# Two-head attention pairs, spatial MLP and channel MLP: the inverse of the sums turned on TensorE, the bits made by GpSimd

**Trace summary.** How to read it: one execution, slowest core, us unless ns; L and a number is a source line. 1 busy time by engine, 2 the same in 40 slices (tenths; PEclk the granted TensorE clock), 3 DMA queues, 4 the chain that set the end, 5 groups by cost and what they waited for, 6 DMA issues and landing times.

```text
span 740.8 us, 11692 instructions
## 1 busy us (share of the span) xinstructions
PE 662.4 (89%) x3548; PEld 590.4 (80%) x3548; DVE 466.2 (63%) x878; ACT 320.1 (43%) x675; POOL 361.7 (49%) x340
## 2 busy tenths in 40 slices
PE   6998778777878799793999999799999989999997
PEld 2897568677767698693988999689899868999886
DVE  5998476566657696182546648855556698555544
ACT  2886466555656586141124424252332432233310
POOL 2867467563735360169100103465666775556630
PEclk9999899988988899896999999999999999999999
DMA  4867676656666632143100001111112105111102
GB/s 147 258 129 155 126 147 127 147 124 126 123 132 122 114 71 54 33 155 105 58 1 0 1 1 58 57 58 58 57 58 104 67 15 185 58 57 57 58 0 86
DMA packets 42206, 64.60 MB, mean 87 GB/s; under 512 B 17112, under 2 KB 26744, under 8 KB 42168
## 3 DMA queue, kind: packets, MB, share of 16 engines
q1 hardware_dynamic: 40504, 58.62, 31.9%
q0 software_dynamic: 1344, 5.51, 2.5%
q10 hardware_dynamic: 320, 0.01, 0.0%
HBM read 48.63 MB, written 4.67 MB: 72 GB/s over the span
## 4 chain that ended last, share of the span: by engine, by line
PE 54%; DMA 24%; POOL 5%; SPq 5%; issue 5%; DVE 4%; ACT 1%; DVEq 0%; POOLq 0%; ACTq 0%
PE bank L711 16%; PE bank L713 16%; PE bank L712 16%; DMA rden_rows<-rden 11%; DMA bit_rows<-bits 7%; DMA lesser<-OT 3%; DMA qk_raw<-kkT 3%; PE bank L756 2%; POOL WspL L535 1%; SPq L394 1%; PE bank L770 1%; PE bank L730 1%; PE bank L731 1%; POOL Qs L535 1%; PE bank L772 1%
## 5 line engine op out<-in xcount | busy, mean ns | idle before, releaser
L1265 DVE TENSOR_SCALAR_CACHE_REDUCE negated<-bank 128x768 bf16<-128x768 f32 x96 | 91.8, 956 | 47.5 <-PE bank L731 43.8
L1041 ACT ACTIVATE PTh<-bank 128x384 fp32r<-128x384 f32 x192 | 85.8, 492 | 74.7 <-PE bank L756 70.1
L1280 DVE SCALAR_TENSOR_TENSOR PTl<-bank,PTh 128x384 fp32r<-128x384 f32 x192 | 98.5, 551 | 10.0 <-ACT PTh L1041 8.0
L1046 ACT ACTIVATE Pe<-bank,neg_max 128x768 f32<-128x768 f32 x96 | 87.0, 906 | 14.1 <-DVE negated L1265 13.9
L756 PE MATMUL bank<-cst,Pe 128*128 128x128 f32 x576 | 88.1, 290 | 3.0 <-DVE PTl L1280 2.9
L711 PE MATMUL bank<-BH,W1H 128*128 128x384 f32 x224 | 77.0, 344 | 7.6 <-DVE U4s L1416 3.4
L756 PEld LDWEIGHTS bank<-cst,Pe 128*128 128x128 f32 x576 | 71.1, 148 | 14.5 <-DVE PTl L1280 4.6
L770 PE MATMUL bank<-PTh,Vs 128*128 128x384 f32 x186 | 76.2, 410 | 2.2 <-ACT OT L1054 2.2
L711 PE MATMUL bank<-W2H,Hh 128*128 128x512 f32 x192 | 75.9, 395 | 1.6 <-DVE Hl L1422 1.0
L713 PE MATMUL bank<-BH,W1L 128*128 128x384 f32 x224 | 76.4, 341 | 0.0
L712 PE MATMUL bank<-BL,W1H 128*128 128x384 f32 x224 | 76.4, 341 | 0.0
(11 more groups left out here) (156 smaller groups left out, 1518.2 us busy)
## 6 DMA issues: line engine op xcount, KB each, us to landing
w_pair<-w_ch SPq DMA_DIRECT2D x16, 1024.0 KB, 4.9
q_raw<-qqT SPq DMA_DIRECT2D x16, 384.0 KB, 5.2
k_raw<-kkT SPq DMA_DIRECT2D x16, 384.0 KB, 5.9
v_raw<-v SPq DMA_DIRECT2D x16, 192.0 KB
Xun<-OT SPq DMA_DIRECT2D x32, 96.0 KB, 5.6
Rden<-rden_rows SPq DMA_DIRECT2D x16, 192.0 KB, 4.7
out<-Y SPq DMA_DIRECT2D x12, 256.0 KB, 2.0
qk_raw<-qqT SPq DMA_DIRECT2D x15, 192.0 KB, 6.0
```

The costliest lines, as they stand in the source:

```text
L1041: nc.scalar.activation(dst, src, ACT.Copy).then_inc(done, 1)
L1046: nc.scalar.activation(Pe[n % 2][:, :].rearrange("p (c n) -> p c n", c=2), bank[:, 2 * (n % 2):2 * (n % 2) + 2, 0:C], ACT.Exp, bias=neg_ma ...
L1265: nc.vector.tensor_scalar(halves(negated[:, :]), bank[:, 2 * (n % 2):2 * (n % 2) + 2, 0:C], -SCALE, NO_MATCH, ALU.mult, ALU.min, accum_out ...
L1280: nc.vector.scalar_tensor_tensor(out=PTl[m][part], in0=pt(n, j).rearrange("p (k q) -> p k q", k=HC), scalar=EVERY_KEY, in1=f32(PTh[m][part ...
```

**Starting point.**

| what | value |
|---|---|
| median of 3 runs | 740.04 us |
| profiled execution, its own time | 742.94 us |
| its span | 740.8 us |
| TensorE matmul busy | 662.4 us (89%) |
| VectorE, ScalarE, GpSimd busy | 466.2, 320.1, 361.7 us |
| chain that ended last, by engine | PE 54%, DMA 24%, POOL 5%, SPq 5% |
| of that chain, `rden_rows<-rden` | 11% |
| of that chain, `bit_rows<-bits` | 7% |
| 50 to 290 us: TensorE's hash waits for `qk_raw` | 33.3 us in 10 waits |
| copies of the sums (one a head, 16) | start from 33.4 to 295.4 us |

**Computes.**

```python
q_bits = einsum("bhsd,dk->bhsk", q, proj) > 0          # 6 planes; k_bits likewise
mask = (q_bits @ 2**arange(6))[:, :, :, None] == (k_bits @ 2**arange(6))[:, :, None, :]
scores = where(mask, q @ k.T / 8, -1e9)
attn = exp(scores - scores.max(-1))
x = (attn / (attn.sum(-1) + 1e-9)) @ v                 # 2 x 768 x 512
h = relu(x @ w_in); u, vv = split(h)                   # 512 each
gated = u * (w_spatial @ layernorm(vv) + b_spatial)
x = gated @ w_out
out = x + relu((layernorm(x) * g_ln) @ w_ch1) @ w_ch2  # hidden 2048
```

**Patch.** The inverse of the sums is taken on VectorE two tiles earlier in the head (tile 3 of six instead of tile 5), turned by TensorE from 128x6 to 6x128 into the free end of the hash bank, copied by ScalarE to `turned` and stored in six rows of 128 values. The queue asks for the stored inverse (`rden_to_all`) after the loads and the store of the bits instead of ahead of them. The bits: ScalarE copies the hash bank to `signs`, GpSimd makes the bits from it, after it has split the next head and done its piece or pair; TensorE's next hash waits for ScalarE's copy. Pairs are completed in even heads from 6 on and pieces of weights split in odd ones, and at the end pairs and denominators alternate. At the start GpSimd makes all four splits of the first head (VectorE and ScalarE made some of them), two planes are loaded instead of four and the others negated from them, and the load of head 2 waits for more of the first work.

The diff, without the declarations of semaphores:

```diff
         Rden.append(put("Rden1", [P, S], F32))
+        signs = [put(f"signs{s}", [P, W], F32) for s in range(2)]
         sum_copy = [put(f"sum_copy{s}", [P, T], F32) for s in range(2)]
         den_part, den, rden = (put(n, [P, T], F32) for n in ("den_part", "den", "rden"))
+        turned = put("turned", [T, P], F32)
         end_b = cursor[0]
...
         PT_BANKS = (4, 5)
-        HASH_BANK = 7
+        HASH_BANK, TURNED = 7, slice(C, C + P)
         FIRST_BITS = 2 * QUAD
...
             sp.sem_inc(scores_ready, SCORES_START)
-            for start in (hash_mm, bits_made):
+            for start in (hash_mm, bits_made, hash_copied, rden_turned, rden_copied):
                 sp.sem_inc(start, 1)
...
-                sp.wait_ge(rden_done, hh + 1)
-                sp.dma_start(rden_rows[hh, :].rearrange("(t p) -> p t", t=T), rden[:, :],
-                             allow_slow_non_contiguous=True).then_inc(rden_out, 16)
+                sp.wait_ge(rden_copied, hh + 2)
+                sp.dma_start(rden_rows[hh, :].rearrange("(t p) -> t p", t=T), turned[:, :]).then_inc(rden_out, 16)
...
                     move(h - 1, 0)
-                if h > 1:
-                    rden_to_all(h - 2)
                 if h + 3 < HEADS:
...
                     load_qk(h + 3)
+                if h > 1:
+                    rden_to_all(h - 2)
                 if h > 0:
...
             sp.wait_ge(head_split, 4)
+            sp.wait_ge(q2_in[0], 16)
+            sp.wait_ge(first_hash, 2)
             load_head(2, 0)
...
-            def split_qk(hh, s, first=False):
+            def split_qk(hh, s):
...
                 hi_of(Qs[s][:, :], q_raw[s][:, :], head_split)
-                if first:
-
-                    pool.wait_ge(first_split, 4)
-                    pool.sem_inc(head_split, 3)
-                else:
-                    pool.wait_ge(k_in[s], 16 * (hh // 2 + 1))
-                    hi_of(KH[s][:, :], k_raw[s][:, :], head_split)
-                    pool.wait_ge(head_split, n + 2)
-                    lo_of(Qs[s][D:P, :], q_raw[s][D:P, :], Qs[s][D:P, :], head_split)
-                    pool.wait_ge(head_split, n + 3)
-                    lo_of(KL[s][0:D, :], k_raw[s][0:D, :], KH[s][0:D, :], head_split)
+                pool.wait_ge(k_in[s], 16 * (hh // 2 + 1))
+                hi_of(KH[s][:, :], k_raw[s][:, :], head_split)
+                pool.wait_ge(head_split, n + 2)
+                lo_of(Qs[s][D:P, :], q_raw[s][D:P, :], Qs[s][D:P, :], head_split)
+                pool.wait_ge(head_split, n + 3)
+                lo_of(KL[s][0:D, :], k_raw[s][0:D, :], KH[s][0:D, :], head_split)
                 pool.wait_ge(head_split, n + 4)
+
+            def make_bits(hh, s):
+
+                pool.wait_ge(hash_copied, hh + 1)
+                if hh >= 3:
+                    pool.wait_ge(bits_out[s], 16 * ((hh - 1) // 2))
+                nc.gpsimd.tensor_scalar(bits[s][:, :], signs[s][:, :], least[:, :], weight[:, :],
+                                        ALU.is_ge, ALU.mult).then_inc(bits_made, 1)
...
                 s = hh % 2
-                split_qk(hh, s, first=hh == 0)
+                split_qk(hh, s)
+                if hh >= 2:
+                    denominators(hh - 2)
                 if hh == 1:
                         load_piece(n)
-                elif hh % 2 == 0 and 2 <= hh < 2 + 2 * KD:
-                    split_piece(hh // 2 - 1)
-                elif hh >= 5 and hh % 2:
-                    complete((hh - 5) // 2)
-                if hh >= 2:
-                    denominators(hh - 2)
+                elif hh % 2 and hh < 3 + 2 * KD:
+                    split_piece((hh - 3) // 2)
+                elif hh % 2 == 0 and hh >= 6:
+                    complete((hh - 6) // 2)
+                if 1 <= hh < HEADS - 1:
+                    make_bits(hh + 1, (hh + 1) % 2)
                 split_v(hh, s)
+            complete(NP - 3)
             denominators(HEADS - 2)
+            complete(NP - 2)
             denominators(HEADS - 1)
-            for p in range(NP - 2, NP):
-                complete(p)
+            complete(NP - 1)
             for n in range(KD, PIECES):
...
+            def turn(hh):
+
+                pe.wait_ge(rden_done, hh + 1)
+                pe.wait_ge(rden_copied, hh + 1)
+                nc.tensor.transpose(bank[0:T, HASH_BANK, TURNED], rden[:, :], ident).then_inc(rden_turned, 1)
+
             def first_planes(src, side, to):
...
                     transposes(g0 + n, n)
+                    if n % T == T - 1 and n > T:
+                        pe.wait_ge(hash_copied, hh0 + n // T + 3 if hashed else HEADS)
+                        turn(hh0 + n // T - 1)
                     if hashed and n % T == 1:
-                        pe.wait_ge(bits_made, hh0 + n // T + 2)
+                        pe.wait_ge(hash_copied, hh0 + n // T + 2)
+                        if n > T:
+                            pe.wait_ge(rden_copied, hh0 + n // T)
                         pe.wait_ge(qk_in, 32 * (hh0 + n // T + 2))
...
                     v_tile(b, t)
+                    if b == 0 and t == 2:
+                        turn(HEADS - 1)
                     if b > 0 and t >= 2:
...
+            def copy_hash(hh, s):
+
+                act.wait_ge(hash_mm, hh + 1)
+                passed(act)
+                act.wait_ge(bits_made, hh - 1)
+                nc.scalar.activation(signs[s][:, :], bank[:, HASH_BANK, 0:W], ACT.Copy).then_inc(hash_copied, 1)
+
             def steps(pair, which, hashed, last=False, first=False):
...
                                 pt(n, j).rearrange("p (k q) -> p k q", k=HC), pt_hi)
+                    if hashed and n % T == 1:
+                        copy_hash(hh0 + n // T + 2, (n // T) % 2)
+                    if n % T == T - 1 and n > T:
+                        copy_turned(hh0 + n // T - 1)
+
+            def copy_turned(hh):
+
+                act.wait_ge(rden_turned, hh + 2)
+                passed(act)
+                act.wait_ge(rden_out, 16 * (hh + 1))
+                nc.scalar.activation(turned[:, :], bank[0:T, HASH_BANK, TURNED], ACT.Copy).then_inc(rden_copied, 1)
...
             act.wait_ge(planes_clear, 1)
-            for a in range(4):
-                rows = slice(a // 2 * D, (a // 2 + 1) * D)
-                act.dma_start(planes[rows, a * NB:(a + 1) * NB], proj).then_inc(planes_in, 16)
+            for side in range(2):
+                act.dma_start(planes[side * D:(side + 1) * D, 3 * side * NB:(3 * side + 1) * NB], proj).then_inc(planes_in, 16)
             act.wait_ge(warm_ready, 1)
             rounded(Q2[0][0:D, :], q_raw[0][0:D, :], first_split)
-            act.wait_ge(k_in[0], 16)
-            rounded(KH[0][:, :], k_raw[0][:, :], first_k_hi)
-            act.sem_inc(first_split, 1)
             act.wait_ge(first_split, 1)
...
                     nc.scalar.activation(Vf[b][:, t, :], bank[:, far(b) + t % HC, :], ACT.Relu).then_inc(v_relu, 1)
+                    if b == 0 and t == HC:
+                        copy_turned(HEADS - 1)
                     if b > 0 and t + HC < T:
...
                                         ALU.is_ge, ALU.mult).then_inc(bits_made, 1)
+                dve.wait_ge(bits_made, hh + 1)
+                dve.sem_inc(hash_copied, 1)
...
                 passed(dve)
-                dve.wait_ge(rden_out, 16 * (hh + 1))
+                dve.wait_ge(rden_turned, hh + 1)
                 nc.vector.reciprocal(rden[:, :], den[:, :]).then_inc(rden_done, 1)
...
                         copy_sums(hh0 + n // T - 1, (n // T - 1) % 2)
-                    if n % T == T - 1 and n > T:
+                    if n % T == HC and n > T:
                         inverse(hh0 + n // T - 1)
-                    if hashed and n % T == 1:
-                        if n > T:
-                            dve.wait_ge(bits_out[(n // T) % 2], 16 * (pair + 1))
-                            passed(dve)
-                        make_bits(hh0 + n // T + 2, (n // T) % 2)
-
             def finish():
...
                     nc.vector.memset(f32(operand[D:P, :]), 0.0).then_inc(rows_clear, 1)
-            dve.wait_ge(planes_in, 64)
-            nc.vector.tensor_scalar(planes[:, NB:3 * NB], planes[:, NB:3 * NB], -1.0, 1.0, ALU.mult,
-                                    ALU.mult).then_inc(planes_signed, 1)
+            dve.wait_ge(planes_in, 32)
+            for side, plus in enumerate((0, 3 * NB)):
+                rows, minus = slice(side * D, (side + 1) * D), (1 + side) * NB
+                nc.vector.tensor_scalar(planes[rows, minus:minus + NB], planes[rows, plus:plus + NB], -1.0, 1.0,
+                                        ALU.mult, ALU.mult).then_inc(planes_signed, 1)
             dve.wait_ge(signs_made, 2 + 3 * G)
...
             first_bits(Q2[0], 0, least, weight, 0)
-            dve.wait_ge(head_split, 1)
-            nc.vector.tensor_tensor(Qs[0][D:P, :], q_raw[0][D:P, :], f32(Qs[0][D:P, :]), ALU.subtract).then_inc(first_split, 1)
```

(7 more changed lines are left out.)

**Estimate beforehand.** The prediction took the attention stage to be bound by the SyncE queue and the transfers it waits for. Heads, end and start summed to 740 - 48 - 10 + 3 = 685 us; it predicted 686 us, range 668 to 710.

**Outcome.** The kernel now needs 9.7% less time.

The changed kernel takes 667.6 us (median of 4 runs, 666.58 to 668.62) against 739.92 us for the kernel before (median of 4, one execution more than in the table above): a ratio of 0.903, 95% interval 0.900 to 0.906. The profiled execution has a span of 664.8 us.

The account below looks back on a forecast made before the run.

Parts of the forecast that it names:

- the SyncE queue and its transfers set the length of a head: Attention stage: bound by the SyncE queue and the transfers it waits for, not by an engine; mean head 17.5 us.
- Why the store cost: SyncE queue in attention: the inverse stored in six rows takes an estimated 2 to 3 us instead of 9 to 10.
- The length of a head: Attention heads: mean 14.2 us after the change, 3.2 us less for each of 15 heads, 48 us in all.
- I put them at 15 us and the others at 13.5: Every second attention head: bits and next hash load come late behind GpSimd's completed pair, 15 us; other heads 13.5 us.
- The four operations of a completed pair: GpSimd in every second attention head: the bits stand behind these operations, estimated at 6.5 us.
- The 12.5 us that the prediction read for such a head: Attention, TensorE busy at full clock: 69 matmuls in 10 us at 14 a tile, so six tiles take some 12.5 us.
- The end: End of attention: stores, broadcast and split of spatial weights form a shorter chain; 10 us counted as gain.
- the chain to the split spatial weights: End of attention: two stores of 10.1 us, 4.04 us of broadcast, then GpSimd's split; 15 us shorter.
- The start: First head: loses 2 to 4 us as GpSimd makes all its splits alone; 3 us in the sum.
- Slower through GpSimd between hash and store: Attention heads: GpSimd delays bits and splits, 1 us more per head, 752 us; chance of slower 0.05.

**Why the prediction was right, and which terms were off.**

The forecast was 686 us, range 668 to 710, faster with a chance of 0.93. The kernel took 667.6 us: the direction and the mechanism held, the gain was 72 us where 54 were forecast, and the time came in 0.4 us below the range. The gain depends on the chip: on two others the kernel before took 726.7 and 725.2 us, while variants that keep nearly all of the change stayed at 666.0 and 667.6 us, a gain of 58 to 61 us.

The main cause is the store of the inverse of the sums. It used to leave as 768 single words a head; now it leaves as six rows. Put alone into the kernel before, the turned store gave 671.1 us, where the kernel before took 726.7 us on the same chip. Its 15 heads took 202.0 us, 199.5 with the whole change and 262.0 before (profiled on the first chip). The changed kernel with its store word by word again took 709.8 us, though part of that is a wait of VectorE for the last store (21.7 us) that came with it.

**That the SyncE queue and its transfers set the length of a head: right.** The chain before showed the store of the bits (6.09 us) and the store of the inverse (9.14 us) one behind the other. After, transfers are 3% of the chain instead of 24%, and TensorE 80%.

**Why the store cost: half seen.** The prediction counted the queue's wait of 9 to 10 us. It left out that the store slows the transfers issued behind it. In the changed kernel, a word-by-word store of constants that nobody reads or waits for cost 33 us in 14 heads and put the landing of the bits from 2.2 to 10.6 us. Moving the wait behind the loads, in the kernel before, gave only 16 us (710.6 beside 726.7), since the queue then waited 11 to 15 us for the bits stuck behind the store. With the store in rows, the same move in reverse changed nothing (667.6 us). The Trainium skill, "DMA: Bandwidth & Descriptors", section "Queues, rings and completion order", says that each transfer engine consumes its descriptors in ring order; the landing times agree with that: with the added store the last transfer ahead of it went from 3.0 to 3.6 us, the bits behind it from 2.2 to 10.6 us. Ring order is not all of it, since loads that GpSimd issued from a queue of its own slowed too, from 3.4 to 10.9 us. How much of the loss comes by which of the two was not separated.

**The length of a head, 14.2 us forecast, 13.3 measured: the mis-sized term.** By the two profiles the gain was 76.0 us (the profiled execution before took 742.94 us, 3 us over the median), 21 more than the sum of the forecast: 14.5 here, 6.0 at the start, 0.5 at the end. The step that failed was "I put them at 15 us and the others at 13.5", by which GpSimd's work makes bits and load late in every second head. The four operations of a completed pair were sized well: 6.5 us by estimate, 6.6 in the chain (113.53 to 120.17 us). From the copy of the sums to the finished bits such a head takes 10.4 us (110.95 to 121.30 us). The prediction gives no figure for the load that follows. For the hash its second half landed in 6.4 us before and 3.5 us after (medians), in this head in 3.4 us; so the hash is served at 125.66 us and hardly waits, 2.1 us in 200. What sets the head is TensorE's own work, busy 197.7 of these 200 us. The 12.5 us that the prediction read for such a head count 14 matmuls a tile and leave out the eight of the hash. The trace of before also held the right figure: its first two heads take 13.4 and 13.3 us (VectorE's copies of the sums, one a head, at 33.40, 46.79 and 60.09). The first store of the inverse leaves at 44.7 us, and the heads lengthen from the third on, which takes 19.5 us.

**The clock: part of the same gain.** It had no term of its own in the prediction. In 240 to 260 us before, the granted clock was 0.84 and TensorE idle for 4.3 of 20 us; the transposes of one tile were followed by 4.35 us without a matmul, and the matmuls after that came every 0.32 us instead of every 0.17 to 0.18, the half level (1.2 of 2.4 GHz). From 40 to 240 us the mean granted clock was 0.89 before and is 1.00 in the changed kernel. The Trainium skill, "TensorE: Matmul & The Clock Gate", Part 1, has these two levels and a fall when the engine is idle; the trace agrees.

**The end, 10 us forecast, 10.5 measured: right in size, in part by luck.** The last store lands in 1.16 us instead of 10.09, without another of 10.11 ahead of it. But the chain to the split spatial weights became 7.8 us shorter and not 15: TensorE gets them 43.3 us after the last copy of the sums instead of 51.1. The other 2.7 us of the gain lie behind that and were not explained. The chain did not shrink more, since the store of the inverse now starts 12 us after the inverse is ready, behind tiles of the MLP, and TensorE still runs dry in 255 to 275 us (11.6 of 20 us busy), waiting for the spatial weights.

**The start, 2 to 4 us lost by forecast, 3.0 gained: wrong.** The step was that GpSimd makes all splits of the first head alone. It does, and ends the last at 10.43 us, but what the first scores wait for is the first bits, and these wait for the planes. Two loads of planes instead of four are issued in 1.20 instead of 2.49 us, the signs begin at 4.83 instead of 7.63 us, and the first scores start at 11.84 instead of 14.78 us. The planes give 1.9 us of it (VectorE's bits of the keys begin at 10.71 instead of 12.58 us). The other 1.1 us come from the very step that was to cost time: before, VectorE made the keys' low part (0.95 us) between these bits and the first scores; now GpSimd has it ready before.

**Slower through GpSimd between hash and store: it did not come.** With the bits back on VectorE the kernel took 665.96 us, which is as fast within what two chips differ. What the other parts add to the turned store alone is 4.1 us at the start and 2.5 us in the heads. The 2.5 do not come from the bits, as the heads took 198.8 us with these back on VectorE; what gives them was not separated.

**What to carry to other kernels.**

Count packets, not bytes: a transfer of 3 KB in single words can be the most expensive one of a loop, and moving its wait mostly hands the delay to whatever is issued behind it (16 us gained against 56 for changing the form, on the same chip). If a vector lies across partitions and has to be stored, turn it on TensorE first; a transpose, a copy and six rows cost less than 768 words. And when a suspected transfer is taken out, look how long the loop's first turns take, before the transfer bites: here 13.4 and 13.3 us, the later result. Landing times of that stretch would have misled: the second half of the load for the hash took 5.4 and 6.3 us (medians of two stretches) between 15 and 44 us of the trace before, ahead of the first store of the inverse, and 3.5 us in the changed kernel's loop.

**What was not expected of the hardware.**

- The packets of the queue took 31.9% of the 16 transfer engines' 740.8 us before and 29.1% of 664.8 us after, with the same bytes: 42.9 us of all 16 engines for 16 stores, 2.7 us a store, though each took 9 to 10 us to land. This is no fixed price: with 14 word-by-word stores of constants added to the changed kernel the share was 36.1% of 699.8 us, 59 us more than without them or 4.2 us a store. The kernel lost 2.4 us a store by them. How the three figures belong together is not shown.
- These added stores slowed the loads of another queue as well: two loads of 384 KB issued by GpSimd landed in 10.9 us instead of 3.4.
- The kernel before took 739.9 us on one chip, 726.7 and 725.2 us in the other two batches, and spread over 724.1 to 731.3 us within one of them, while the kernels with the store in rows stayed within 665.9 to 673.3 us. The two variants with a word-by-word store of the inverse spread over 702.0 to 714.2 and 707.7 to 715.9 us. The kernels that hang on their transfers are the ones that vary; why was not looked into.
